# Attention pairs 4 to 15 inside the layer tiles: results in other PSUM banks, and the next pair's local scores moved directly behind them

### What was edited?

The local output of pairs 4 to 15 goes to banks 2 and 3 and the group output to bank 0. On TensorE, `results(i)` is followed at once by `scores(i + 1)`, then `transpose_ln(t - 1, 1)`, `group_scores(i + 1)`, and then the second chunk. `scores` of pairs above 4 now waits for `gout_copied`, `group_scores` for `out_added`; the same number of waits stands in front of each. On VectorE the addition of the mask becomes a step of its own (`add_band`) that runs ahead of `group_max`, and `add_scales` stands ahead of `split_ln(t - 1, 1)` in all tiles. On ScalarE `copy_group_out` stands ahead of `split_ln(t - 1, 1)` in all tiles. No instruction of computation is added or removed.

```diff
         def o_ps_pair(i, bank, at, count):
-            return ps[:, pair_banks(i) + bank, at:at + count]
+            return ps[:, pair_banks(i) + (bank if i < FRONT else (2, 3, 0)[bank]), at:at + count]
...
 (ScalarE, tiles with chunks)
-                    if len(chunks) == 2:
-                        split_ln(t - 1, 1)
-                        copy_group_out(i)
-                    else:
-                        copy_group_out(i)
-                        split_ln(t - 1, 1)
+                    copy_group_out(i)
+                    split_ln(t - 1, 1)
...
+            def add_band(i):
+                n = i % 2
+                dve.wait_ge(scores_ready, i + 1)
+                dve.wait_ge(prT_ready, 4 * (i - 1))
+                scores = s_ps(i).rearrange("p b (s k) -> p b s k", k=KEYS)
+                nc.vector.tensor_tensor(pr[n][:], scores, band_bf[:].unsqueeze(1).broadcast_to([P, 2, SLOTS, KEYS]),
+                                        ALU.add).then_inc(banded, 1)
...
                 if i is not None and i > FRONT:
+                    if i >= BANDED:
+                        add_band(i)
                     group_max(i)
                     local_shift(i)
...
-                if i is not None and len(chunks) == 1:
+                if i is not None and chunks:
                     add_scales(i)
                 if t >= FRONT:
                     split_ln(t - 1, 1)
-                if i is not None and len(chunks) == 2:
-                    add_scales(i)
...
 (scores)
-                need(pe, out_added, 3 * (was + 1))
+                if i > FRONT:
+                    pe.wait_ge(gout_copied, i)
+                else:
+                    need(pe, out_added, 3 * (was + 1))
...
 (group_scores)
-                need(pe, gout_copied, was + 1)
+                if i > FRONT:
+                    pe.wait_ge(out_added, 3 * i)
+                else:
+                    need(pe, gout_copied, was + 1)
...
 (transpose_ln, tile 11, half 1)
-                    pe.wait_ge(gout_copied, PAIRS)
+                    pe.wait_ge(out_added, 3 * PAIRS)
...
 (down, g = 3, c = 1)
-                    pe.wait_ge(prT_copied, 4 * PAIRS)
+                    pe.wait_ge(out_added, 3 * PAIRS)
...
 (TensorE, a tile with a pair)
-                    if i > FRONT:
-                        group_scores(i)
-                        scores(i)
                     hidden(t)
                     if t:
                         transpose_ln(t - 1, 0)
...
                     for g, c in chunks[:1]:
                         down(g, c)
-                    if len(chunks) == 2:
+                    results(i)
+                    if i + 1 < PAIRS:
+                        scores(i + 1)
+                    if t:
                         transpose_ln(t - 1, 1)
-                    results(i)
-                    if t and len(chunks) < 2:
-                        transpose_ln(t - 1, 1)
+                    if i + 1 < PAIRS:
+                        group_scores(i + 1)
                     for g, c in chunks[1:]:
                         down(g, c)
```

More of the change, by code:

```diff
@@ L1089, in local_shift @@
                 if i >= BANDED:
-                    dve.wait_ge(prT_ready, 4 * (i - 1))
-                    nc.vector.tensor_tensor(pr[n][:], scores, band_bf[:].unsqueeze(1).broadcast_to([P, 2, SLOTS, KEYS]),
-                                            ALU.add).then_inc(banded, 1)
                     dve.wait_ge(banded, i - BANDED + 1)
```

### What does the profiler show before the change?

The page is one execution under the profiler, slowest core; times in us unless marked ns, Lnnn a source line. Parts: engine busy times, 40 slices in busy tenths (PEclk is TensorE's granted clock), DMA queues, the critical chain, the costliest instruction groups (busy, mean ns, idle before and its releaser), DMA issues.

```text
span 684.6 us, 12761 instructions
## 1 busy us (share of the span) xinstructions
PE 674.1 (98%) x4767; PEld 599.0 (88%) x4767; DVE 436.3 (64%) x828; ACT 404.1 (59%) x849; POOL 205.8 (30%) x301
## 2 busy tenths in 40 slices
PE   7899999999999999999999999999999999999998
PEld 4677889889889899999899988999889999889986
DVE  6889875664662323357787779965665676555563
ACT  4678865655564656466656666655444766444544
POOL 6998854553523465402112231400000000000000
PEclk9999999999999999999999999999999999999999
DMA  8963331321100000535534445343222336332202
GB/s 289 313 183 122 108 105 43 123 81 69 35 1 1 1 1 1 184 139 212 189 138 152 179 162 214 122 187 109 109 108 107 119 124 240 143 115 107 108 2 92
DMA packets 18446, 82.78 MB, mean 121 GB/s; under 512 B 1872, under 2 KB 5968, under 8 KB 15056
## 3 DMA queue, kind: packets, MB, share of 16 engines
q1 hardware_dynamic: 18384, 81.96, 34.1%
HBM read 62.56 MB, written 19.40 MB: 120 GB/s over the span
## 4 chain that ended last, share of the span: by engine, by line
PE 92%; DVE 3%; POOL 2%; issue 1%; ACT 1%; POOLq 0%; ACTq 0%; DVEq 0%
PE ps L1633 29%; PE ps L1610 26%; PE ps L1497 15%; PE ps L1466 12%; PE ps L1481 2%; PE ps L1438 1%; PE ps L1376 1%; PE ps L1388 1%; PE ps L1424 1%; PE ps L1413 1%; PE ps L1506 1%; PE ps L1398 1%; DVE soft L1095 1%; DVE pr L1099 0%; DVE w_split L1156 0%
## 5 line engine op out<-in xcount | busy, mean ns | idle before, releaser
L1610 PE MATMUL ps<-y_parts,w_parts 128*128 128x384 f32 x1008 | 184.7, 336 | 0.0
L1610 PEld LDWEIGHTS ps<-y_parts,w_parts 128*128 128x128 f32 x1008 | 177.2, 188 | 3.8 <-ACT part L949 0.2
L1633 PE MATMUL ps<-wo,g_hi 128*128 128x512 f32 x576 | 178.2, 390 | 0.0
L1633 PEld LDWEIGHTS ps<-wo,g_hi 128*128 128x128 f32 x576 | 107.5, 188 | 20.6
L1633 PE MATMUL ps<-wo,g_lo 128*128 128x512 f32 x288 | 113.0, 392 | 0.0
L1282 DVE TENSOR_TENSOR h<-ps,part 128x384 f32<-128x384 f32 x72 | 40.0, 555 | 99.8 <-PE ps L1610 99.5
L1497 PE MATMUL ps<-ln_hi,w_split 128*128 128x384 f32 x384 | 103.2, 339 | 0.0
L949 ACT ACTIVATE part<-ps 128x384 f32<-128x384 f32 x72 | 35.2, 489 | 70.8 <-PE ps L1610 70.8
L1466 PE MATMUL ps<-w_split,x_hi 128*128 128x512 f32 x288 | 73.1, 396 | 0.6 <-DVE xT L1150 0.5
L1497 PEld LDWEIGHTS ps<-ln_hi,w_split 128*128 128x128 f32 x384 | 69.8, 188 | 0.2
L1497 PE MATMUL ps<-ln_lo,w_split 128*128 128x384 f32 x192 | 64.3, 335 | 0.0
(11 more groups left out here) (114 smaller groups left out, 950.0 us busy)
## 6 DMA issues: line engine op xcount, KB each, us to landing
w_parts<-w_kept SPq DMA_DIRECT2D x16, 1792.0 KB, 7.4
w_kept<-w_parts SPq DMA_DIRECT2D x8, 1792.0 KB, 6.7
qk_in<-in_qk SPq DMA_DIRECT2D x16, 586.0 KB, 4.6
vblk<-in_v_blocks SPq DMA_DIRECT2D x16, 384.0 KB, 5.4
v<-in_v_rows SPq DMA_DIRECT2D x16, 288.0 KB
result<-o_sb SPq DMA_DIRECT2D x18, 256.0 KB, 6.0
xT<-in_w_in SPq DMA_DIRECT2D x8, 512.0 KB, 8.0
raw_wo<-in_w_out SPq DMA_DIRECT2D x8, 512.0 KB, 8.9
```

Source lines behind the costliest of these rows:

```text
L1610: last = nc.tensor.matmul(product_ps(s, k), w[:, m, a, c, :], y_parts[:, n, b, c, :], start=(not adds and c == 0 and m == 0 and n == 0), s ...
L1633: last = nc.tensor.matmul(o_ps(tile), g[n][:, t * P:(t + 1) * P], wo[:, p, w, f, :], start=(first and m == 0), stop=(done and m == 2))
```

### How fast was the old version?

| | us |
|---|---|
| median of 3 runs | 686.27 (685.71 to 686.37) |
| the profiled execution | 686.41 |
| its span, first to last instruction | 684.6 |
| outside the span | 1.8 |
| TensorE busy | 674.1 (98%) |
| VectorE busy | 436.3 (64%) |
| ScalarE busy | 404.1 (59%) |
| GpSimd busy | 205.8 (30%) |

### Did it help?

Change in run time: -0.17%.

The changed kernel takes 684.77 us (median of 19 runs, 684.37 to 686.67), the kernel before 685.94 us in the 19 runs beside it (685.31 to 687.37). The ratio is 0.9983, with a 95% interval of 0.9977 to 0.9989: 1.17 us less, between 0.8 and 1.6. That is clear of no change. It is smaller than the 0.2% that the prediction took as what a measurement can tell; with 19 runs on each side the 95% interval is 0.06% to either side.

A forecast was written before the change was run, and what follows sets the result against it. PE, busy 98% of the span, was taken as the bound. Gains of 0.16 (tiles 1, 2), 0.12 (tile 3), 0.20 (five one-chunk tiles) and 0.50 (tiles 5, 8) sum to 0.98 us: 685.3 us, eight-in-ten range 683.9 to 686.9.

The forecast's parts named there:

- VectorE's chain: Behind one chunk, transposes 0.61 us later delay VectorE's softmax; PE waits 0.21 us for local probabilities, leaving 0.04 a tile.
- PE's 0.31 a pair: On PE, pairs 8 to 15: scores directly behind results save 0.09 + 0.13 + 0.09 = 0.31 us each.
- No exit between results and scores: On PE, going from local results to scores, both 64 x 64, costs no drain; the other reading was 0.13 us a tile.
- The wait at group scores: PE's group scores wait for add_scales; costs between nothing and about 0.1 us, counted as 0.06.
- Tiles 5 and 8: Two-chunk tiles, softmax hidden under the second chunk: 0.31 less 0.06, so 0.25 us gained each, 0.50 together.
- Tiles 0 to 4: Early tiles: gain 0 in tile 0, 0.08 us each in 1 and 2, 0.12 in 3, 0.04 in 4.
- Tile 11: Last tile with a pair, no scores following its results: gain 0.
- Rival 1: VectorE is in time and PE keeps its whole gain: 2.45 us less, 683.8 us; chance 0.17.
- Rival 2: Something between results and scores costs up to 0.27 us in seven tiles, multiplied by VectorE's chain: 687.2 us; chance 0.11.
- Rival 3: No exit from 64 x 64 matmuls is saved, apparent exits being the next block's wait queue: 686.3 us; chance 0.07.
- The 0.12 for the order of add_band and group_max: On VectorE, add_band ahead of group_max shortens the steps from 1.35 to 1.23 us, 0.12 saved.
- PE's list of waits: Expected sign in the profile: PE waiting for VectorE's local probabilities some six times, 0.1 to 0.2 us, once before.

The follow-up runs named there:

- e1: The changed kernel with VectorE's add_band of the next pair moved ahead of split_ln(t - 1, 1), into idle time; 684.0 us, 0.9971 of the kernel before.
- e2: The changed kernel with the layer-norm transposes put back between results and scores; 685.68 us, 0.9994 of the kernel before.
- e3: The changed kernel with group_max again ahead of add_band on VectorE; 685.86 us, 1.0001 of the kernel before.
- e5: e1 with add_scales freeing bank 2 first and group scores waiting for two of its three additions; 683.05 us, 0.9957 of the kernel before.
- e6: The changed kernel with add_scales freeing bank 2 first and group scores waiting for two of three additions; 684.38 us, 0.9976 of the kernel before.

### Why was the prediction right?

The forecast was 685.3 us and a gain of 0.98; the gain measured is 1.17 in the medians and 1.11 in the stretch. The two steps that carry it, PE's gain and VectorE's chain that takes most of it back, are borne out by e1, e2, e3 and e5; two terms inside PE's gain were mis-sized and make up for each other, which is luck. Point by point, R to R of the following tile where not said otherwise:

- **PE's 0.31 a pair.** Right as a sum. Without the two waits (e5) hidden starts at R + 2.56 instead of 2.90 and is 0.01 shorter: 0.35. Of its three terms only the first was right in size. Results and scores together take 1.43 instead of 0.84 + 0.74, so 0.15 is won where 0.13 was counted. Group scores take 0.64 in e5 instead of 0.83, 0.19 less and not 0.09, since the 0.74 ahead of the mask matmul was not their bare pace. And hidden was to be 0.09 shorter, as it is behind a chunk, but behind group scores it takes 150.58 - 145.01 = 5.57, against 5.58 before. So what makes hidden longer is not the price of leaving the 64 x 64 form, since it is there behind group scores too; only behind a chunk, in tiles 6 and 9 of the changed kernel, does hidden take 5.48. What the 0.09 is stays open.
- **No exit between results and scores**, the choice that the prediction made between 0.018 and 0.13: right, and the blocks even overlap. The Trainium skill, TensorEngine Tiling (Array Packing), section Tiling Modes, says that a change of mode, not of the tile alone, drains TensorE. The trace agrees, with 144.28 - 142.85 = 1.43 us for both blocks, and e2, which puts a full-array block between them, gives the gain back.
- **The wait at group scores.** Nearly right: it ends at R + 1.98 to 1.99, just beyond the 1.89 to 1.97 of the prediction. It costs 0.11, as e5 and e6 show, where 0.06 was counted and 0.1 was the upper bound.
- **VectorE's chain.** Right: L1189 at R + 2.75 (predicted 2.77), L1133 done at R + 9.23 (9.25), L1406 at R + 9.29 (9.31). PE waits 0.12 there and not 0.21: with that chain out of the way (e1) it comes at R + 9.17 and not at R + 9.10, held up already at group scores. The later of the two times decides, so the sum keeps: a tile takes 14.91 us where tiles 6 and 9 took 14.97 and 14.98 before, 0.06 to 0.07 less where 0.04 was predicted, 0.3 for five of them where 0.20 was.
- **Tiles 5 and 8.** Together with the one-chunk tile before each of them, 34.22 to 33.88 and 34.16 to 33.83: 0.34 and 0.33, so 0.27 each where 0.25 was predicted.
- **Tiles 0 to 4.** Tile 0 lost 0.03 (predicted 0), while the way from hidden(0) to its R became 0.05 shorter; tiles 1 and 2 gained 0.09 and 0.03 (0.08 each), tile 3 gained 0.09 (0.12). In tiles 1 and 2 the 0.08 comes at the group scores (0.64 instead of 0.74 ahead of the mask, less 0.02 at the mask matmuls), not at hidden, which takes 5.57 and 5.59 behind them, against 5.58 before. Tile 2 gives back 0.05 of it in the group output of tile 3, the block that differs between kernels for no cause known (see e6).
- **Tile 11** was put at 0 and gained about 0.01 beyond its one-chunk share.

Rival 1 (VectorE in time) falls by e1, e3 and e6. Rival 2 (something between results and scores) falls by the rows: the blocks overlap. Rival 3 (no exit saved) falls by the 1.43 us of both blocks, by e5, where hidden starts 0.34 earlier behind R, and by e2. The 0.12 for the order of add_band and group_max was right against the kernel before (L1187 to L1095 took 1.96 there, L1189 to L1097 takes 1.85 now); taken over into the expectation of e3 it was too small, since within the new code the exchange costs 0.18 to 0.20.

One expectation on how to see it was wrong: PE's list of waits names L1406 on VectorE once, as before, and not six times. Three new waits stand in the view of the source line, under PE's weight load, and two more tiles show theirs in the spacing of the blocks alone.

### What carries over to other kernels?

When the blocks of an engine that has no idle time are reordered, follow each result it hands over to the in-order list of the engine that takes it: a block moved back by 0.61 us took all that stood behind it on VectorE along, and ate most of a saving that was real. Then look for idle time in that list in front of the delayed step, and move work that is already possible into it: that edit on VectorE alone brought 0.86 us back. And a price read off one neighbour (0.83 against 0.74 at group scores) holds for that neighbour; the pace that counts is the one in front of the block that will really follow. And a stage is judged by its own stretch: the spans of two executions differed by another 0.95 us ahead of everything that was changed.

### What did the runs show of the hardware that was not expected?

- Two blocks of 64 x 64 matmuls with different operands and banks interleave at their border: in the rows of tile 7 of the changed kernel two of the 40 scores matmuls start (143.48 and 143.49) among the last three of the results (143.48, and two from 143.53), and so in each of the tiles 3 to 10.
- Behind the same block, group scores took 0.83 us with 64 x 64 scores next, 0.74 with the mask matmuls next, and 0.64 with hidden next (e5, and tiles 1 and 2 of the changed kernel).
- The first VectorE instruction to use the result of the one in front of it, with two semaphore waits ahead of it instead of one, started 0.07 us later (e3, 1.42 against 1.35 us from L1106 to L1097; the wait as the cause is argued, not isolated).
- A signal of VectorE to TensorE that comes just late costs twice: 0.06 us of waiting at R + 1.98 (0.55 instead of 0.49), and 0.05 more as the six matmuls behind it take 0.69 instead of 0.64 us. The same holds at L1406, whose block takes 0.66 us against 0.60.
